# The range check of a linear-attention kernel through one summed tile, and its state update on VectorE alone

**Profiler page.** The page is one execution under the profiler, slowest core; times in us unless marked ns, Lnnn a source line. Parts: engine busy times, 40 slices in busy tenths (PEclk is TensorE's granted clock), DMA queues, the critical chain, the costliest instruction groups (busy, mean ns, idle before and its releaser), DMA issues.

```text
span 834.9 us, 13344 instructions
## 1 busy us (share of the span) xinstructions
PE 791.8 (95%) x4570; PEld 750.8 (90%) x4570; DVE 523.0 (63%) x1068; ACT 339.0 (41%) x652; POOL 196.2 (24%) x216
## 2 busy tenths in 40 slices
PE   2867999999999999999999999999999999999996
PEld 2655999998999989999999989999999999999996
DVE  7778676576565656666665764756766676543332
ACT  3335644343434434434434443344434344334332
POOL 4476822113111311121221131112112212000000
PEclk9966799999999999999999999999999999999999
DMA  7772211202202302203202122023022030000000
GB/s 197 245 219 57 57 27 32 58 11 76 58 2 57 86 4 57 57 2 86 58 1 57 23 65 59 1 58 86 1 58 57 1 86 29 1 1 29 1 1 31
DMA packets 18862, 43.65 MB, mean 52 GB/s; under 512 B 2272, under 2 KB 14688, under 8 KB 18400
## 3 DMA queue, kind: packets, MB, share of 16 engines
q1 hardware_dynamic: 14736, 33.24, 16.4%
q10 hardware_dynamic: 4048, 9.44, 3.3%
HBM read 37.95 MB, written 4.72 MB: 51 GB/s over the span
## 4 chain that ended last, share of the span: by engine, by line
PE 81%; DMA 2%; issue 1%; DVE 1%; ACT 1%; SPq 0%; ACTq 0%
PE BANKS L965 58%; PE MISC L965 20%; DMA out<-OUT 2%; PE BANKS L1076 2%; PE MISC L988 1%; PE MISC L995 1%; SPq L347 0%; ACT RH L634 0%; DVE OUT L799 0%; DVE RL L870 0%; DVE Rraw L864 0%; ACT Rraw L627 0%; ACT OUT L561 0%; DVE X2L L876 0%; ACT X2H L639 0%
## 5 line engine op out<-in xcount | busy, mean ns | idle before, releaser
L627 ACT ACTIVATE Rraw<-BANKS 128x384 f32<-128x384 f32 x128 | 63.0, 492 | 245.3 <-PE BANKS L965 245.2
L864 DVE TENSOR_TENSOR Rraw<-BANKS,Rraw 128x384 f32<-128x384 f32 x128 | 71.3, 557 | 133.8 <-ACT Rraw L627 133.7
L965 PE MATMUL BANKS<-RH,W4H 128*128 128x384 f32 x384 | 138.6, 361 | 0.9 <-DVE RL L870 0.8
L965 PE MATMUL BANKS<-X2H,W3H 128*128 128x384 f32 x384 | 131.6, 343 | 0.2 <-DVE X2L L876 0.2
L965 PE MATMUL BANKS<-X2L,W3H 128*128 128x384 f32 x384 | 130.4, 340 | 0.0
L965 PE MATMUL BANKS<-X2H,W3L 128*128 128x384 f32 x384 | 130.3, 339 | 0.0
L965 PE MATMUL BANKS<-RL,W4H 128*128 128x384 f32 x384 | 129.2, 336 | 0.0
L965 PE MATMUL BANKS<-RH,W4L 128*128 128x384 f32 x384 | 129.0, 336 | 0.0
L634 ACT ACTIVATE RH<-Rraw 128x384 fp32r<-128x384 f32 x128 | 67.2, 525 | 73.9 <-DVE Rraw L864 73.9
L435 POOL TENSOR_TENSOR ke<-att 112x512 f32<-112x512 f32 x24 | 29.3, 1220 | 262.3 <-DVE att L740 262.3
L736 DVE RECIPROCAL ki<-att 112x128 f32<-112x128 f32 x96 | 90.0, 941 | 0.0
(11 more groups left out here) (117 smaller groups left out, 1511.6 us busy)
## 6 DMA issues: line engine op xcount, KB each, us to landing
att<-rkw SPq DMA_DIRECT2D x48, 288.0 KB, 4.8
rtok<-r_tok SPq DMA_DIRECT2D x24, 192.0 KB, 4.6
ktok<-k_tok SPq DMA_DIRECT2D x24, 192.0 KB, 4.7
vtok<-v_tok SPq DMA_DIRECT2D x24, 192.0 KB, 4.8
out<-OUT SPq DMA_DIRECT2D x8, 576.0 KB, 5.5
W3raw<-w_in ACTq DMA_DIRECT2D x1, 3072.0 KB, 11.4
W4raw<-w_out ACTq DMA_DIRECT2D x1, 3072.0 KB, 24.4
W1raw<-w_in ACTq DMA_DIRECT2D x1, 1536.0 KB, 9.3
```

The source lines that it names most:

```text
L627: nc.scalar.activation(Rraw[:, fp % 2, :], PR[fp % 2][:, 0:ST], ACT.Copy, scale=0.01).then_inc(act_slope, 1)
L864: nc.vector.tensor_tensor(Rraw[:, fp % 2, :], PR[fp % 2][:, 0:ST], Rraw[:, fp % 2, :], ALU.max).then_inc(dve_relu, 1)
L965: return nc.tensor.matmul(dst, lhsT, rhs, start=start, stop=stop, skip_group_check=True)
```

**Starting point.**

| | before |
|---|---|
| median of 3 runs | 835.83 us (835.47 to 836.62) |
| profiled execution | 836.62 us, span 834.9 us |
| TensorE busy | 791.8 us, 95% |
| VectorE busy | 523.0 us, 63% |
| ScalarE busy | 339.0 us, 41% |
| GpSimd busy | 196.2 us, 24% |

**Reference program.**

```python
def _attn_ref(r, k, v, w, u):
    for t in range(S):
        cur = np.einsum('bhd,bhe->bhde', u[None] * kt, vt)
        y[:, :, t] = np.einsum('bhd,bhde->bhe', rt, state + cur)
        state = wt[:, :, :, None] * state + np.einsum('bhd,bhe->bhde', kt, vt)

def _moe_ref(x, w_in, w_out, g_ln):      # d_ff 1024
    h = x @ w_in
    sm = softmax(h)                      # max, exp, sum + 1e-9
    solu = h * sm
    ln = (solu - mean) / sqrt(var + 1e-6) * g_ln
    return ln @ w_out

def _moe2_ref(x, w_in, w_out):           # d_ff 2048
    h = x @ w_in
    return np.maximum(0.01 * h, h) @ w_out
```

**Modification.** The tiles `ki` and `junk` go. The reciprocals are written into `ke`, so the first of them waits until the transposes of the present chunk's `ke` are done. GpSimd adds reciprocals and decays into a borrowed place (`range_of`: a part of `LN` for the first three chunks, `A` afterwards) before it overwrites `ke` with the end keys; ScalarE sums that place in one pass in slot 1, where it made two passes in slot 7 of the chunk before. The first mask of a chunk waits for that pass where the place is `A`.

The decayed old state is no longer made on GpSimd. VectorE masks the new part out of PSUM into `fresh` and then makes one multiply-and-add for each of the four pairs, with the last decay as a scalar per partition, in place of two wider ones.

```diff
@@ -131,8 +131,6 @@
         kt = att[:, :, 1, :, :]
         ct = att[:, :, 2, :, :]
         ke = sb("ke", [PD, PAIRS, CH])
-        ki = sb("ki", [PD, PAIRS, CH])
-        junk = sb("junk", [PD, PAIRS, CH])
         rb = sb("rb", [PD, PAIRS, 2, CH])
         rtok = sb("rtok", [CH, MODEL])
         ktok = sb("ktok", [CH, MODEL])
@@ -160,7 +158,7 @@
         nbias = sb("nbias", [CH, 1])
         mhalf = sb("mhalf", [CH, 1])
 
-        spread = sb("spread", [PD, 2 * NCH])
+        spread = sb("spread", [PD, NCH])
         total = sb("total", [PD, 1])
         tame = sb("tame", [PD, 1])
         ones = sb("ones", [PD, 1])
@@ -212,14 +210,14 @@
         act_rb, rb_clear = sem("act_rb"), sem("rb_clear")
         act_slope, act_hi, act_x2, act_out = sem("act_slope"), sem("act_hi"), sem("act_x2"), sem("act_out")
         dve_decay, dve_inv, dve_keys, dve_masked = sem("dve_decay"), sem("dve_inv"), sem("dve_keys"), sem("dve_masked")
-        dve_diag, dve_y, dve_state = sem("dve_diag"), sem("dve_y"), sem("dve_state")
+        dve_diag, dve_y, dve_fresh, dve_state = sem("dve_diag"), sem("dve_y"), sem("dve_fresh"), sem("dve_state")
         dve_x, dve_max, dve_nmax, dve_he = sem("dve_x"), sem("dve_max"), sem("dve_nmax"), sem("dve_he")
         dve_bn, dve_mv, dve_zeps, dve_zsq, dve_var, dve_nmean = sem("dve_bn"), sem("dve_mv"), sem("dve_zeps"), sem("dve_zsq"), sem("dve_var"), sem("dve_nmean")
         dve_relu, dve_lo, dve_x2 = sem("dve_relu"), sem("dve_lo"), sem("dve_x2")
         pool_q, pool_ke, pool_ruk, pool_dv, pool_rstd, pool_bias = (
             sem("pool_q"), sem("pool_ke"), sem("pool_ruk"), sem("pool_dv"), sem("pool_rstd"), sem("pool_bias"))
 
-        act_range, pool_decay = sem("act_range"), sem("pool_decay")
+        pool_range, act_range = sem("pool_range"), sem("act_range")
         judged, pe_tame, guarded = sem("judged"), sem("pe_tame"), sem("guarded")
         gclear, gld, gld_v, gkv, gdve = sem("gclear"), sem("gld"), sem("gld_v"), sem("gkv"), sem("gdve")
         act_table = sem("act_table")
@@ -261,6 +259,12 @@
         def first(b, m):
 
             return isinstance(b, int) and b * CPB + m < CPS
+
+        def range_of(b, m):
+
+
+            place = LN[:, CPS - 1, 0:PAIRS * CH] if first(b, m) else A[:, :, :, :].rearrange("p a h t -> p (a h t)")
+            return place[0:PD, :].rearrange("p (a t) -> p a t", a=PAIRS)
 
         def keys_of(b, m):
 
@@ -430,15 +434,14 @@
             def end_keys(b, m):
                 p = m % 2
                 wait(pool, dve_keys, chunks(b, m, 1, 1))
-                wait(pool, pe_keT, chunks(b, m))
+                if first(b, m):
+                    wait(pool, act_range, m)
+                else:
+                    wait(pool, pe_y, chunks(b, m, PAIRS))
+                nc.gpsimd.tensor_tensor(range_of(b, m), ke[:, :, :], ct[:, p, :, :], ALU.add).then_inc(pool_range, 1)
+                wait(pool, pool_range, chunks(b, m, 1, 1))
                 last = ct[:, p, :, CH - 1:CH].broadcast_to([PD, PAIRS, CH])
                 nc.gpsimd.tensor_tensor(ke[:, :, :], kt[:, p, :, :], last, ALU.mult).then_inc(pool_ke, 1)
-
-            def decayed_state(b, m):
-
-                wait(pool, dve_state, states(b, m - 1))
-                last = ct[:, m % 2, :, CH - 1:CH].broadcast_to([PD, PAIRS, PC])
-                nc.gpsimd.tensor_tensor(fresh[:, :, :], state[:, :, :], last, ALU.mult).then_inc(pool_decay, 1)
 
             def own_token(b, m, part):
                 if part == 0:
@@ -491,8 +494,6 @@
                         decayed_queries(b, m + 1)
                     if s == 4:
                         own_token(b, m, 1)
-                        if 0 < m % CPB < CPB - 1:
-                            decayed_state(b, m)
                     if t == 8 and exists(b, m + 1):
                         end_keys(b, m + 1)
 
@@ -582,14 +583,6 @@
                 nc.scalar.activation(XH[:, :, :].rearrange("p k t -> p (k t)"), XT,
                                      ACT.Copy).then_inc(act_x, 1)
 
-            def take_range(b, m):
-
-                wait(act, dve_inv, chunks(b, m, PAIRS, PAIRS))
-                for i, part in enumerate((ki[:, :, :], ct[:, m % 2, :, :])):
-                    wait(act, act_range, chunks(b, m, 2, i))
-                    nc.scalar.activation(junk[:, :, :], part, ACT.Copy,
-                                         accum_out=spread[:, bass.ds(chunks(b, m, 2, i), 1)]).then_inc(act_range, 1)
-
             def item(b, m, s):
                 if exists(b, m):
                     if s == (2 if first(b, m) else 1):
@@ -613,8 +606,11 @@
                         exp_rows(b, n)
 
             def item_end(b, m, s, attend=True):
-                if attend and s == 7 and exists(b, m) and exists(b, m + 1):
-                    take_range(b, m + 1)
+                if attend and s == 1 and exists(b, m):
+                    at = chunks(b, m)
+                    wait(act, pool_range, chunks(b, m, 1, 1))
+                    nc.scalar.activation(range_of(b, m), range_of(b, m), ACT.Copy,
+                                         accum_out=spread[:, bass.ds(at, 1)]).then_inc(act_range, 1)
                 for n in due(b, m, s, "rows"):
                     normalise(b, n)
 
@@ -672,7 +668,6 @@
             load_weights(0)
             act.wait_ge(rb_clear, 1)
             part_heads(0, 0)
-            take_range(0, 0)
             for i in range(1, LEAD + 1):
                 item(0, *slot_of(i))
                 item_mid(0, *slot_of(i))
@@ -731,18 +726,20 @@
 
             def inverse(b, m, a):
                 if a == 0:
-                    wait(dve, act_range, chunks(b, m, 2))
+                    wait(dve, pe_keT, chunks(b, m))
                 wait(dve, dve_decay, chunks(b, m, PAIRS, a + 1))
-                nc.vector.reciprocal(ki[:, a, :], ct[:, m % 2, a, :]).then_inc(dve_inv, 1)
+                nc.vector.reciprocal(ke[:, a, :], ct[:, m % 2, a, :]).then_inc(dve_inv, 1)
 
             def undecayed_keys(b, m):
                 wait(dve, dve_inv, chunks(b, m, PAIRS, PAIRS))
-                nc.vector.tensor_tensor(kt[:, m % 2, :, :], kt[:, m % 2, :, :], ki[:, :, :],
+                nc.vector.tensor_tensor(kt[:, m % 2, :, :], kt[:, m % 2, :, :], ke[:, :, :],
                                         ALU.mult).then_inc(dve_keys, 1)
 
             def mask(b, m, a):
                 wait(dve, pe_scores, chunks(b, m, PAIRS, a + 1))
                 wait(dve, pe_y, chunks(b, m, PAIRS, a - 1))
+                if a == 0 and not first(b, m):
+                    wait(dve, act_range, chunks(b, m, 1, 1))
                 nc.vector.tensor_tensor(A[:, a % 2, :, :], SCO[a % 2].rearrange("p (h t) -> p h t", h=2),
                                         causal[:, :].unsqueeze(1).broadcast_to([CH, 2, CH]),
                                         ALU.mult).then_inc(dve_masked, 1)
@@ -766,11 +763,11 @@
                     wait(dve, pe_y, chunks(b, m, PAIRS))
                     nc.vector.tensor_tensor(state[:, :, :], own, which, ALU.mult).then_inc(dve_state, 1)
                 else:
-                    wait(dve, pool_decay, fresh_count(b, m))
-                    for h in range(2):
-                        cols = slice(h * D, (h + 1) * D)
+                    nc.vector.tensor_tensor(fresh[:, :, :], own, which, ALU.mult).then_inc(dve_fresh, 1)
+                    wait(dve, dve_fresh, fresh_count(b, m))
+                    for a in range(PAIRS):
                         ins = nc.vector.scalar_tensor_tensor(
-                            state[:, :, cols], own[:, :, cols], heads[:, h * D:h * D + 1], fresh[:, :, cols],
+                            state[:, a, :], state[:, a, :], ct[:, m % 2, a, CH - 1:CH], fresh[:, a, :],
                             ALU.mult, ALU.add)
                     ins.then_inc(dve_state, 1)
 
@@ -916,7 +913,7 @@
             run(B - 1, batch_steps(True))
 
 
-            dve.wait_ge(act_range, 2 * NCH)
+            dve.wait_ge(act_range, NCH)
             nc.vector.tensor_reduce(total[:, :], spread[:, :], AX.X, ALU.add).then_inc(judged, 1)
             dve.wait_ge(judged, 2)
             nc.vector.tensor_scalar(tame[:, :], total[:, :], LIMIT, None, ALU.is_le).then_inc(judged, 1)
```

**Forecast.** TensorE was taken to set the time after the first 85 us, so only the ramp counted: 1.15 + 0.9 - 0.2 = 1.85 us, rounded up to 2.0 us, giving 837.8 us, range 835.9 to 840.2 us.

**Effect.** The kernel now needs 1.1% more time.

The changed kernel takes 844.96 us (843.20 to 847.94, 4 runs) against 835.79 us (835.47 to 836.62, 4 runs). The ratio is 1.0112, with a 95% interval of 1.0081 to 1.0144: slower by some 9 us, where 2 us were forecast.

What follows compares the result with a forecast made beforehand.

Steps and rivals of the forecast that it cites:

- the longer state update: VectorE's state update each chunk: 0.73 us becomes an estimated 1.3 us, covered in the ramp only by rounding 1.85 up to 2.0 us.
- the range check: GpSimd's added sum and ScalarE's single pass in place of two: +1.15 us at the fourth chunk, +0.9 at the start, -0.2 returned.
- that the kernel became slower: Whole kernel: slower by over 0.2% was given a chance of 0.55, within 0.2% 0.38, faster by over 0.2% 0.07.
- Away from the ramp: After the first 85 us TensorE sets the time and other engines have room, so the change costs nothing there.
- The longer stretch of GpSimd at the start: First chunk: another 1.15 us of GpSimd work beside VectorE's four scans holds them about 0.9 us longer, +0.9 us.
- The sum in front of the end keys: GpSimd at the fourth chunk: the added sum, 1.05 us plus some 0.1 us of semaphore, lands in full, +1.15 us.
- The weight split on VectorE that had waited 1.29 us for ScalarE: In the ramp: earlier weight splits on ScalarE, rid of its second pass, may return 0.2 us.

**Why the prediction was wrong.**

**The main cause.** The kernel became 9 us slower because VectorE's new state update reads both its tensors from SBUF, the old state and the masked new part, and each such instruction stands still while GpSimd, which splits the weights in the ramp, runs one of its own instructions. The four updates of a chunk take 1.0 us undisturbed and took 2.82 and 4.08 us for the third and fourth chunk, where one chunk at a time goes round all engines and TensorE waits for it. With the new state update alone in the old kernel the time went from 836.65 to 843.77 us; with the old state update put back into the changed kernel it was 837.92 us, a ratio of 1.0007 (0.9988 to 1.0026) to the kernel before; with the same four instructions reading the new part from PSUM it was 837.62 us, and the updates took 0.99 us in the middle of GpSimd's splits. The Trainium skill ("SBUF — State Buffer", in "SBUF: two separate sides") states that a VectorE instruction with two SBUF inputs and a GpSimd instruction that reads SBUF contend for one shared pair of ports, and that the one that comes second is blocked until the other is done. The trace of the changed kernel agrees: an update that began at 67.55 us ended at 69.68 us, 0.1 us behind the end of GpSimd's split.

**The step that failed** was the price of the longer state update. The forecast took it from 0.73 us to an estimated 1.3 us, gave it nothing where TensorE is full and 0.15 us in the ramp, by rounding up. Undisturbed it measured 0.54 + 1.00 us, 0.24 us over the estimate. In the ramp it measured 0.56 + 2.82 and 0.56 + 4.08 us, and the new state update by itself was worth 7.1 us. The same forecast had used, for the scans that make the running products of the decays, the very fact that decides this: four scans slowed from 1.37 to 3.67 us beside GpSimd. It did not ask which of the new instructions were of the kind that suffers. Its 2 us stood on the range check, for which the runs leave -1.0 to +2.2 us; that the kernel became slower, as it held likelier than not, came by a path that it had priced at next to nothing. The trace of before had the answer: the wide update of the fourth chunk, which reads its new part from PSUM, took 0.74 us at 90.80 us beside three splits, while the product of keys and reciprocals at 93.19 us, both in SBUF, took 3.09 us in place of 0.69.

**The second miss: a wait of TensorE can cost its clock too, and the forecast had no term for that.** The two slow updates lost 2.82 - 1.00 = 1.8 us and 4.08 - 1.00 = 3.1 us, and more came back from them. Behind the second one TensorE waited 2.25 us for the low part of the hidden activations, its granted clock dropped from 2.4 to 1.2 GHz, and the 18 matmuls of 512 columns behind it took 0.63 us each at first in place of 0.40: from the transposes in front of that block to the first matmul behind it 6.30 us went by (101.09 to 107.39 us), before it was 4.52 us (94.20 to 98.72 us), so 1.8 us for the clock on top of the wait. With the new part read from PSUM, or with the old update put back, that wait was gone and the same 18 matmuls ran at 0.40 us each.

**How the delay grows in the trace.** Against the kernel before, TensorE is 0.77 us late at its first expert matmul and 2.94 us late behind the third chunk's slow update. It is 4.28 us late at the transposes of the fourth chunk's end keys, 6.89 us behind the fourth chunk's slow update, and 8.67 us behind the 18 matmuls. The steps that follow the slow updates and the clock are 2.17 + 2.61 + 1.78 = 6.6 us; with the new state update alone in the old kernel TensorE was 6.5 us late at the same place. The other 0.77 + 1.34 = 2.1 us belong to the range check.

**What held.** Away from the ramp nothing was lost that matters: TensorE is busy 99.95 of 100 us between 600 and 700 us, as forecast, and 8.9 us of the delay are there when the first result is stored. The longer stretch of GpSimd at the start was forecast to hold the scans 0.9 us longer; they went from 3.67 to 4.59 us, and back to 3.68 us with the sum left out, and the first expert matmuls started 0.77 us later. The sum in front of the end keys was forecast at 1.15 us; it took 1.27 us, and the transposes of the fourth chunk slipped by a further 1.34 us against the third chunk's matmuls (2.94 us late, then 4.28 us). The weight split on VectorE that had waited 1.29 us for ScalarE no longer waited, as forecast; whether that gave 0.2 us back is not shown, as VectorE then waited 2.35 us for a transfer where it had waited 1.21 us.

**What stays open.** Whether the range check on its own costs anything. The traces show its terms, 2.0 us in the start of the fourth chunk's transposes, but the kernel with it alone took 1.0007 (0.9988 to 1.0026) of the time before, and the changed kernel without the sum can't be told from the changed kernel (1.0115, 1.0058 to 1.0171). The forecast sum of 2 us lies inside the first interval and so does zero. The trace of the kernel with the range check alone shows how such a delay can vanish and come back. The fourth chunk's transposes start 1.98 us late, but TensorE's granted clock is at its full level from about 90.5 us on, where it came back near 93.4 us before, and the 18 matmuls start 0.2 us early (94.25 against 94.45 us). In the same execution (840.46 us, the longest of ten) the product of keys and reciprocals then takes 6.56 us beside GpSimd's splits, TensorE waits 0.91 and 1.54 us behind it, matmuls of 384 columns go from 0.34 back to 0.52 us, and the first store comes 3.4 us late.

**What to carry to other kernels.**

Before a VectorE instruction is added beside a busy GpSimd, count its tensor inputs in SBUF: with one of them in PSUM it kept its time, with both in SBUF it stood still until GpSimd's instruction was over, here up to 2.4 us for 0.3 us of work. Of the four narrow instructions one met such a wait at the third chunk and two at the fourth; whether a single wide one would have lost less was not tried. And a wait of TensorE in a ramp has to be priced with the clock that it can cost the matmuls behind it, here 1.8 us behind a wait of 2.25 us.

**What the runs showed of the hardware that was not expected.**

- The engine that came second lost all: the updates grew from 1.0 to 4.08 us, while the three splits beside them kept 7.0 us (7.03 us before, 7.01 us after). It works the other way too. Before and after, GpSimd's power on 128 single values took 4.35 and 4.34 us while VectorE made three weight splits in a row beside it, and 0.60 us in a quiet place. One of the updates got in between two splits of GpSimd; the power did not get in between two of VectorE's.
- How long such an instruction stands still depends on when it starts. With the old update put back, the product of keys and reciprocals took 6.56 us beside four splits in a row, and 0.69 us alone; before it was 3.09 us, with the update from PSUM 1.45 us. Single runs of the kernel before ranged over 6 us (833.10 to 839.34), and such alignments in the ramp may be a part of that; this was not tried.
